# Pooled v on GpSimd instead of TensorE in the first four attention pairs, and a new order of that stage

## What was changed

GpSimd sums v in all pairs now. `pool_v` is called for pairs 0 to 3 too, and `outputs` has one form:

```diff
                 def pool_v(n):
                     pool.wait_ge(v_loaded[n if n < AHEAD else 0], loads(n))
-                    if n > AHEAD:
-                        pool.wait_ge(v_pooled, n - AHEAD)
-                        pool.wait_ge(out_ready, n)
+                    if n:
+                        pool.wait_ge(v_pooled, n)
+                    if before(n) is not None:
+                        pool.wait_ge(out_ready, before(n) + 1)
...
-                    pooled = [(s["v_pool"], 0)]
-                    if n < AHEAD:
-                        pooled = [(inp(n)[2], r) for r in range(POOL)]
-                    else:
-                        pe.wait_ge(v_pooled, n - AHEAD + 1)
+                    pe.wait_ge(v_pooled, n + 1)
                     for h in range(2):
                         for kh in range(2):
-                            for i, (v, r) in enumerate(pooled):
...
+                            last = nc.tensor.matmul(
+                                b[D * h:D * (h + 1), 1, OUT_POOL].rearrange("p (t g) -> p t g", g=GQ),
+                                s["v_pool"][:, kh, D * h:D * (h + 1)], s["prob_pool_t"][:, kh, :, h],
+                                start=(kh == 0), stop=(kh == 1))
```

`before(n)` is the pair that used the same set of work tiles. The four dummies behind the scores of pair 1 go; two now stand ahead of each turn and each output of pairs 1 to 3:

```diff
+                def busy_for_turns(n):
+                    pe.wait_ge(prob_copied, 4 * n)
+                    keep_busy(BUSY)
+
+                def busy_for_outputs(n):
+                    pe.wait_ge(combined, n)
+                    for _ in range(BUSY):
+                        nc.tensor.matmul(hidden[:, 0, 0:P], zeros, zeros, start=True, stop=True)
...
-BUSY = 4
+BUSY = 2
```

```diff
                 load_w_in(0)
+                load_qk(3)
                 load_v(1)
-                load_qk(3)
                 load_w_in(1)
+                load_qk(4)
+                load_w_in(2)
                 load_v(2)
```

126 lines of the change are left out of this document (69 added, 57 removed).

## The program it belongs to

```python
q_d = q.reshape(B, H, Sd, factor, D).mean(axis=3)      # factor 4: 576 -> 144; k_d, v_d likewise
out_d = sm_attn(q_d, k_d, v_d)                         # softmax attention on 144 keys
out_up = np.repeat(out_d, factor, axis=2)
mask = np.abs(pos[:, None] - pos[None, :]) < factor    # local part: 7 keys around each query
scores = np.where(mask, scale * np.matmul(q, k.transpose(0, 1, 3, 2)), -1000000000.0)
out_local = np.matmul(softmax(scores), v)
attn = (out_up + out_local)
x = attn.transpose(0, 2, 1, 3).reshape(B * S, H * D)   # 2304 tokens of 512
h = x @ w_in                                           # 512 x 2048
g = h * np.tanh(softplus(h))
return g @ w_out                                       # 2048 x 512
```

## Baseline

| | us |
|---|---|
| median of 3 runs | 530.21 |
| lowest, highest | 529.08, 530.81 |
| the profiled execution | 530.69 |
| its span, first to last instruction | 528.9 |
| PE busy in it | 505.3 (96%) |
| DVE, ACT, POOL busy | 231.3, 179.4, 117.8 |

### One profiled run, no edit

The page is one execution under the profiler, slowest core; times in us unless marked ns, Lnnn a source line. Parts: engine busy times, 40 slices in busy tenths (PEclk is TensorE's granted clock), DMA queues, the critical chain, the costliest instruction groups (busy, mean ns, idle before and its releaser), DMA issues.

```text
span 528.9 us, 9249 instructions
## 1 busy us (share of the span) xinstructions
PE 505.3 (96%) x3828; PEld 450.1 (85%) x3828; DVE 231.3 (44%) x464; ACT 179.4 (34%) x383; POOL 117.8 (22%) x152
## 2 busy tenths in 40 slices
PE   7879979899999999989999989999999999999995
PEld 6778869788899998878988888889899999999994
DVE  4841697798622223363554626636222222222220
ACT  2554464574421112353534435334311111111111
POOL 3753164563310000213413305133000000000000
PEclk9995899999999999989999999999999999999998
DMA  8980432113110001131121322301010000000001
GB/s 269 299 297 1 172 134 94 47 47 95 49 61 0 1 0 30 58 115 31 64 64 32 94 69 87 94 7 42 2 40 21 0 1 1 25 36 1 0 1 59
DMA packets 15642, 33.59 MB, mean 64 GB/s; under 512 B 1776, under 2 KB 1904, under 8 KB 15600
## 3 DMA queue, kind: packets, MB, share of 16 engines
q1 hardware_dynamic: 15600, 33.00, 19.6%
HBM read 28.28 MB, written 4.72 MB: 62 GB/s over the span
## 4 chain that ended last, share of the span: by engine, by line
PE 84%; DVE 6%; ACT 4%; issue 3%; DMA 2%; POOL 1%; SPq 0%; ACTq 0%; DVEq 0%; POOLq 0%
PE acc L548 35%; PE hidden L531 34%; PE hidden L504 3%; PE att L442 2%; PE att L429 2%; PE att L504 2%; PE att L483 1%; PE acc L504 1%; DMA out<-stage 1%; DVE g_low L708 1%; PE att L465 1%; DVE g_high L706 1%; DVE w_out_low L713 1%; DMA const<-in_const 1%; PE att L455 1%
## 5 line engine op out<-in xcount | busy, mean ns | idle before, releaser
L531 PE MATMUL hidden<-x_high,w_in_high 128*128 128x384 f32 x384 | 132.5, 345 | 0.7 <-ACT g_full L840 0.7
L531 PE MATMUL hidden<-x_high,w_in_low 128*128 128x384 f32 x384 | 131.3, 342 | 0.0
L531 PE MATMUL hidden<-x_low,w_in_high 128*128 128x384 f32 x384 | 130.8, 341 | 0.0
L840 ACT ACTIVATE g_full<-hidden 128x384 f32<-128x384 f32 x96 | 47.3, 492 | 244.5 <-PE hidden L531 241.9
L706 DVE CAST g_high<-g_full 128x384 fp32r<-128x384 f32 x96 | 40.8, 425 | 200.6 <-PE acc L548 158.2
L548 PE MATMUL acc<-w_out_high,g_high 128*128 128x512 f32 x288 | 114.8, 399 | 0.0
L548 PE MATMUL acc<-w_out_high,g_low 128*128 128x512 f32 x288 | 113.4, 394 | 0.0
L548 PE MATMUL acc<-w_out_low,g_high 128*128 128x512 f32 x288 | 113.3, 393 | 0.0
L531 PEld LDWEIGHTS hidden<-x_high,w_in_high 128*128 128x128 f32 x384 | 73.6, 192 | 6.0 <-ACT g_full L840 1.5
L531 PEld LDWEIGHTS hidden<-x_low,w_in_high 128*128 128x128 f32 x384 | 73.6, 192 | 3.1
L531 PEld LDWEIGHTS hidden<-x_high,w_in_low 128*128 128x128 f32 x384 | 73.5, 191 | 0.0
(11 more groups left out here) (95 smaller groups left out, 504.5 us busy)
## 6 DMA issues: line engine op xcount, KB each, us to landing
v_win<-in_v_win SPq DMA_DIRECT2D x16, 320.0 KB
q_t<-in_q SPq DMA_DIRECT2D x16, 296.0 KB, 2.9
k_t<-in_k SPq DMA_DIRECT2D x16, 296.0 KB, 3.4
v_in<-in_v SPq DMA_DIRECT2D x16, 288.0 KB
out<-stage SPq DMA_DIRECT2D x18, 256.0 KB, 2.1
w_in_raw<-in_w_in SPq DMA_DIRECT2D x16, 256.0 KB, 11.3
w_out_raw<-in_w_out SPq DMA_DIRECT2D x16, 256.0 KB, 5.1
const<-in_const SPq DMA_DIRECT2D x1, 224.0 KB, 4.3
```

What stands on the lines that cost most here:

```text
L531: last = nc.tensor.matmul(hidden[:, g % HB, 0:TB], w, x[:, k, cols], start=(k == 0 and i == 0), stop=(k == KT - 1 and i == 2))
L840: nc.scalar.activation(g_full[:, g % 2], hidden[:, g % HB, 0:TB], ACT.Mish).then_inc(mish_ready, 1)
```

## On the chip

The edit saved 2.6% of the run time.

| | before | changed |
|---|---|---|
| median, us | 529.64 (526.8 to 530.81, 4 runs) | 515.42 (514.14 to 516.02, 4 runs) |
| profiled execution, us | 530.69 | 515.61 |
| its span, us | 528.9 | 513.8 |

The ratio is 0.9736, with a 95% interval of 0.9692 to 0.978: faster by 2.6%. By the medians that is 14.2 us; by the profiled executions, against which the sum of the prediction was made, it is 15.1 us, where the sum said 13.4.

What follows compares the result with a forecast made beforehand. It took TensorE's chain through the pooled outputs of four pairs, partly at the lower clock, as the bound, with GpSimd taking over. Terms -13.0 - 3.4 + 1.5 + 1.5 = -13.4 from 530.69 gave 517.3 us, range 513 to 521.

Steps and rivals of the forecast that it cites:

- main step: Stage of pairs 0 to 3: pooled outputs leave TensorE's chain, first product at 40.8 us instead of 53.85.
- The first product, -13.0 said: Start of the layer's products after the stage: 13.0 us earlier, between 10.9 and 17.2.
- the other 4.2 I leave, because DVE's chain per pair gets no shorter: POOL's 6.3 us of waits for DVE's inverses in the stage: `pool_v(0)` fills 2.11, the other 4.2 remain.
- GpSimd takes over as what bounds the stage: Stage before the first product: POOL's work allows a start at 40.8 us, later than TensorE's own 36.95.
- Six tiles and scores: First product to fourth tile of step 0: pair 4's scores leave, tiles run at the upper clock; 3.4 us gained.
- Clock, +1.5 said: End of the stage: TensorE idles more and its clock may fall; costs 1.5 us, bounds -1.6 and 7.
- The first block gives back: First block up to `second_product(0)`: one or two more holds of DVE beside POOL's row cost 1.5 us, bounds 0 and 5.
- Dummies and loads at nothing: Stage: twelve dummies added, four removed, and reordered loads, all costed at nothing; up to 2.0 us if TensorE sets the pace.
- better than the sum: Rival: `pool_v` fills POOL's waits, no clock fall, first block without loss; 511 us, chance 0.10.
- DVE is held behind POOL's row: Rival: three holds of 2 to 3 us on the path to the fourth tile; about 522 us, chance 0.12.
- The rival of a clock that falls early: Rival: the clock falls in mid-stage, two pairs at half speed add 5.2 us, six tiles 2.0; 523 us, chance 0.14.
- the slower one: Rival: the clock stays low from the stage into the first block; 533 us with 40 us of it, chance 0.05.

Runs made afterwards that it cites:

- changed_again: The changed kernel, unchanged, run again on the same chip as three later variants; 516.20 us, ratio 0.971.
- no_dummies: The changed kernel without the twelve dummy matmuls, their waits kept; 515.08 us, ratio 0.9692.
- loads_held: The changed kernel with the loads from w_in 4 on waiting for the outputs of pair 1; 514.57 us, ratio 0.9695.
- gap_in_low_in: The changed kernel with each `low_in` waiting for the end of the one before it; 514.03 us, ratio 0.9677.
- maxima_later: gap_in_low_in, with DVE splitting g and `w_out` of step 0 ahead of pair 4's maxima and pair 4's later work delayed; 510.27 us, ratio 0.9624.
- extra_pool_sum: The changed kernel with one sum of v done twice on POOL in each of the first four pairs, 3.2 us more work; 517.31 us, ratio 0.9762.
- loads_after_stage: The changed kernel with the loads from w_in 4 on waiting for the outputs of pair 3; 518.87 us, ratio 0.9792.
- later_paced_no_dummies: later_and_paced without the twelve dummy matmuls; 510.29 us, ratio 0.963.
- later_and_paced: maxima_later, with every `low_in` from the sixth on also waiting for a `low_out` on DVE; 511.69 us, ratio 0.9644.

## Review

### Why the prediction was right

The main step was as forecast, at 515.4 us against 517.3: with `v_pool` the pooled outputs leave TensorE's chain, and the layer starts 14.5 us earlier (11.2 in the slower trace of changed_again). Which engine bounds the stage then was only half right, and the closeness of the sum owes something to luck, as errors of two to four microseconds met with opposite signs. The terms one by one:

*The first product, -13.0 said, -14.5 measured* (53.78 to 39.24; 40.8 was said). The value was too late. POOL was through at 35.78, 0.4 us above the lower bound of 35.4 and not at 39.6. What failed is "the other 4.2 I leave, because DVE's chain per pair gets no shorter": POOL waited 0.8 us for DVE, not 4.2. The reason given was true, as the last inverse of the stage starts on DVE at 31.11 where it started at 31.07 before, but it does not carry the term: POOL came later to each wait, by the sums of v that stood ahead of it, and found the inverses done. Second, `pool_v` was dearer in the estimate than in fact: 2.2 us in three pairs (10.79 to 13.00 in the first) and not 2.61, because the 1.12 us of its third instruction was no price of the operation but that of a meeting with DVE (an `x_low` from 45.83 to 46.64); here it takes 0.72 three times, and 1.29 only at 34.53, beside an `x_low` again. Against this stood what the sum did not have, TensorE's stop of 1.48 us ahead of 36.97: `low_in(0)` was over at about 37.0, and TensorE came at 39.24. So "GpSimd takes over as what bounds the stage" is half right: POOL's row has 0.6 us of room, and it sets the third tile in several traces, but the first product itself waited for TensorE, 2.2 us behind POOL. The sign that was named for it, waits of TensorE that end on POOL's normalizations or on `low_in`, came in the changed kernel with 0.2 us only (changed_again has 2.1). The two engines came out nearly level, and that -14.5 lies so near to -13.0 is in part luck: POOL was 3.8 us faster than said, TensorE 2.2 us slower than POOL.

*Six tiles and scores, -3.4 said, -2.0 measured* (6.57 to 4.60 us). The scores are off the path as said. The tiles took 4.60 instead of 3.1. In this trace the clock fell at 38.5 for 3.4 us, right under them, and that accounts for all of it.

*Clock, +1.5 said.* That fall is this term, about 1.5 us, in another place than I put it. But it was not what cost the time in general: where the clock was full under these tiles, in no_dummies, changed_again and loads_held, TensorE stood there for DVE by 0.96 to 1.33 us, and the six tiles took 4.5 to 4.8 us all the same. The two causes lie over each other, and the sum had only the clock. The other low stretches of the changed kernel up to step 8, from 14.6, 52.1 and 79.4 and 3.4 us each, cost nothing that shows in the marks: the last one answers to the stretch from 78.13, and no_dummies had more of them at the same time. The two terms together were said at -1.9 and measured at -2.0.

*The first block gives back, +1.5 said, +1.4 measured.* Up to step 4 it was 2.8, and later 1.4. The forecast had put it down to one or two holds of DVE; these came, of the kind that the earlier trace rows let expect (3.69 ahead of `second_product(0)`, 5.54 behind it). The step before it, that DVE's 5.4 us of work "would just do" in TensorE's 5.75, was right too: from 43.46 to 51.54 DVE took 8.1 us, 5.4 without the 2.65 that L666 took beyond its 1.04 in gap_in_low_in. But it means that DVE had no room at all. gap_in_low_in took the long hold away and kept the wait, 2.13 us, and only with the maxima behind the first split was it half gone (1.05 in maxima_later). The size was right, and the cause was named in half: by the trace the hold of 3.69 us is enough for the wait of 2.16, but with the hold gone the wait stayed, so the order of DVE's list is as much its cause.

Here the Trainium skill, "SBUF — State Buffer", section "Who interferes with whom", has the lock over a single instruction. By my estimate from the 1.26 us of a `low_in` that would lengthen a DVE instruction by 1.3 us at most. The trace of the changed kernel does not agree: 4.89 us over four instructions without a gap. With a gap ahead of each the `x_low` does, 1.20, but the `w_out_low` of 2.63 is still 1.9 us over its 0.69 alone.

*Dummies and loads at nothing.* On balance the dummies cost nothing and bring nothing (515.08 against 515.42). The loads were in time in the new order; the stop of 1.5 us that stands in the dummies beside them was not foreseen.

*The sum.* Said: -13.0 - 3.4 + 1.5 + 1.5 = -13.4. Measured in the profiled execution: -14.5 - 2.0 + 1.4 = -15.1. Of the rivals, "better than the sum" was half right: POOL's waits were filled, but a hold and a stop took their share. "DVE is held behind POOL's row" happened in full length (4.89 us) and cost the tiles next to nothing in this one trace, by luck: `x_low` of pair 2 was ready at 41.35, and TensorE, late by the stop and slow by the clock, came to the third tile at 41.40. Without the stop or at the full clock it would have waited, as the traces without the gap show that had the clock full there: 0.96, 1.08 and 1.33 us, and 2.19 in extra_pool_sum. So that rival was right in its mechanism and too dear in its price of 4.5 us. The rival of a clock that falls early, and the slower one, did not come: no low stretch between tile 4 and step 8 was longer than 3.4 us.

### What to carry to other kernels

When work moves from a saturated engine to one that waits, first put the new work into the receiver's waits: what it does ahead of a wait costs nothing up to the length of that wait. Take an operation's price from where its engine met nobody, and keep the longer value as a possible hold. A change of order and a move of work between engines are to be tried apart and together, since here they gave 9, 11 and some 14 us. And a term that a single trace confirms may be standing in for another: the low clock under the first tiles hid a wait for DVE that the next trace of the same program showed.

### What the runs showed of the hardware

- A DVE instruction with two inputs in SBUF that meets a gapless row of GpSimd's instructions is held to the end of the row: 4.89 us over four (gap_in_low_in: 1.20 with a wait between them), and 3.69 and 5.54 us at two other places. With the gaps the holds are shorter and more: there a CAST with one input took 1.43 us instead of 0.35.
- It goes the other way too: the third instruction of `pool_v` took 1.29 us beside an `x_low` of DVE and 0.72 alone.
- TensorE stopped inside its dummies for 0.9 to 1.6 us, without a wait that the profile shows, at the same instruction in eight traces. Each stop ended 1.35 to 1.51 us after a 16 KB packet of instructions had landed that travelled among data loads (300 GB/s from 34.4 to 35.6 us in the changed kernel). In loads_after_stage, with the loads at 8 GB/s and the packet 2.5 us ahead, the same group ran in one piece. That the packet brought TensorE's next instructions is argued.
- In the stage the clock was low for 13.6 us without dummies and 6.8 with them (one trace each), and for 6.8 and 0 us in the pair later_paced_no_dummies and later_and_paced; with dummies it differs from trace to trace, 0 in loads_held. The medians of each pair lie within 1.4 us of each other, the kernel without dummies lower in both.
